# The domain layer's first rounds: an fp32 copy of half the features, quarter sums between the lows of two rounds, and the last tile's outputs in two halves

## The chip, the cores and the metric

One core of one Trainium2 chip runs the whole program. The metric is the device time of one execution in microseconds; three runs of the kernel before gave 713.1, 714.2 and 715.53 us, median 714.2. All durations below come from one profiled execution, which took 715.01 us.

## The reference

Three layers follow each other. An attention over 2 × 8 heads of 576 tokens and width 64 gives x, 1152 tokens of 512 features. A gated layer sends each token to one of eight experts (512 → 1024 → 512 with a ReLU). The domain layer, where the change lies, sends every token through all four of its experts and adds them up with weights of the token:

```python
def _moe2_ref(x, domain_probs, w1, w2):
    N, D = x.shape                      # 1152, 512
    E = w1.shape[0]                     # 4, hidden width 1024
    p = domain_probs / (domain_probs.sum(-1, keepdims=True) + 1e-09)
    out = np.zeros((N, D), dtype=np.float32)
    for e in range(E):
        h = np.maximum(x @ w1[e], 0.0)
        out += p[:, e:e + 1] * (h @ w2[e])
    return out.astype(np.float32)
```

## The kernel before

Each engine has its own list of instructions, written out by hand; semaphores in the dictionary `m` order them across engines. There is no planner: what stands ahead of an instruction in its engine's list is run ahead of it.

**Numbers as pairs.** The matmuls take fp32 numbers as a high part (fp32r, rounded by a ScalarE copy) and a low part (VectorE or GpSimd: number minus high part). A product is three passes over the pairs, `PASSES`: high × high, low weights × high moving, high weights × low moving.

**Expert stage.** Tokens are sorted by expert into slots. `tile` handles 192 slots of expert e, for e from 0 to 7, features on the partitions. On TensorE `up(ft)` computes one of eight 128-wide pieces of the hidden layer into one of four PSUM banks, `down(f)` adds a piece into four output blocks (`down_bank`, two PSUM tiles of two banks), three pieces behind. For each piece ScalarE copies the right half out, VectorE adds it (line 1100), ScalarE takes the ReLU's high part, VectorE the low part (line 1090), which TensorE waits for before `down(f)`, and before `up(ft)` uses the bank again. In these gaps ScalarE, VectorE and GpSimd split the next expert's weights. At a tile's end VectorE reduces each pair of output blocks into `y1` (line 1113, semaphore `x2_sum`), ScalarE copies it to the high part of `x2T` (line 808, `x2_hi`), and VectorE subtracts the low part (line 1116, `x2_lo`). In `x2T_part(hl, pr, col)` `pr` is the half of the features and `col` the tile's first slot, known at run time. In the last tile the three engines also split the weights of domain rounds 0 and 1.

**Domain layer.** There are 16 rounds, four per expert, each with 256 of the 1024 hidden columns. `plain_up(r)`, for rounds 0 and 1 (`PLAIN` = 2), computes six products of 384 tokens × 128 hidden columns, twelve matmuls each, into six banks `UP`. ScalarE takes the ReLU's high part (`plain_highs`, line 845), VectorE the low part (`plain_lows`, line 1172). From round 2 on `strassen_up(r)` uses seven products for eight, which needs sums of quarters of x2 (two halves of the features times two halves of the tokens), kept as pairs in `tX`. `down2(r)` multiplies round r's hidden part by its second weights, tile by tile of 128 tokens, six matmuls each, into two banks in turn; VectorE's `add_y` weighs and adds them into `acc`, and TensorE waits for tile n − 2's add (`y2_added`) before it starts tile n. TensorE's order is round 0, round 1, `down2(0)`, then `strassen_up(r + 1)` and `down2(r)` in turn.

**The quarter sums before.** They need x2 itself, of which only the pair is kept. GpSimd's `x_sums(x)` adds high and low for half x of each quarter's tokens, four instructions of 576 elements per partition (line 608), into `x_sum`. VectorE's `t_sums` (line 1185) makes four subtractions in place, ScalarE's `t_highs` the high parts (line 853), `t_lows` the low ones (line 1192). `x_sum` holds one half at a time, so `x_sums(1)` waits for four low parts of half 0 (`t_lo`). `T_WORK` says after which low of rounds 0 and 1 (n from 0 to 11) VectorE does which part; the last low parts stand between the first adds of `add_y(0)`. GpSimd's list is `x_sums(0)`, the low part of round 1's second weights (`second_low(1)`), `x_sums(1)`, and then `first_low(r)` and `second_low(r)` of each round: four sums of weight quarters, two subtractions for the first weights, one for the second. Before round 0 VectorE also computes each token's shares of the four experts (lines 1154 to 1163, six small instructions).

Of the kernel before, what the change touches and what calls it, by code (L numbers as in the profile page):

```python
# [62 lines left out]
def moe_chain_kernel(nc, q, k, v, s, wg, w1, w2, dp, u1, u2, out):  # L63
# [8 lines left out]
    with ExitStack() as ctx:  # L72
# [85 lines left out]
        x2T = [sb(f"x2T{c}", [P, KD, SLOTS], F32R) for c in "hl"]  # L158

        with ExitStack() as b:  # L160
            x_rows = sb("x_rows", [ROWS_T, 2, DM], F32, b)
            xT = sb("xT", [P, KD, 2, TOK], F32R, b)
            h1T = sb("h1T", [P, LAG + 1, 2, TOK], F32R, b)
            h1_right = sb("h1_right", [P, 2, TOK], F32, b)
            y1 = sb("y1", [P, KD, TOK], F32, b)

        acc = sb("acc", [P, N // P, DM], F32)
        spare = sb("spare", [P, 8, SEVENTH], F32)
        x_sum = spare[:, :, :].rearrange("p (k c) n -> p k c n", c=2)
# [82 lines left out]

        def strassen(r):
            return max(0, r - PLAIN)
# [39 lines left out]
        def x2_quarter(hl, k, x):  # L294

            d, h = divmod(k, 2)
            return x2T[hl][:, 2 * d:2 * d + 2, h * HALF_N + x * SEVENTH:h * HALF_N + (x + 1) * SEVENTH]

# [209 lines left out]
        def _(pool):  # L508
# [139 lines left out]
            x_sums(0)  # L648
            second_low(1)
            x_sums(1)  # L650
# [13 lines left out]
        def _(act):  # L664
# [123 lines left out]
            def tile(t, col, more="", last=False, split=None):  # L788
# [17 lines left out]
                for pr in range(2):  # L806
                    act.wait_ge(m[more + "x2_sum"], t * 2 + (pr + 3))
                    sc.activation(x2T_part(0, pr, col), y1[:, 2 * pr:2 * pr + 2, :], ACT.Copy).then_inc(m[more + "x2_hi"], 1)
# [40 lines left out]
            def t_highs(x):  # L849

                for n, k in enumerate((0, 1, 3, 2)):
                    act.wait_ge(m["t_step"], x * 4 + n + 1)
                    sc.activation(t_part(0, k, x), x_sum[:, k, :, :], ACT.Copy).then_inc(m["t_hi"], 1)

            def strassen_highs(r):

                if r == PLAIN:
                    act.wait_ge(m["t_lo"], 8)
# [12 lines left out]
            plain_highs(0, lambda n: t_highs(0) if n == 5 else None)  # L871
# [12 lines left out]
        def _(dve):  # L884
# [292 lines left out]
            def t_sums(x, half_):  # L1177
# [3 lines left out]
                for n, (out_, a_, b_) in enumerate(((k11, k12, k11), (k12, k22, k12), (k22, k22, k11), (k21, k21, k22))):  # L1181
                    if n // 2 == half_:
                        if n > 0:
                            dve.wait_ge(m["t_step"], x * 4 + n)
# [412 lines left out]
```

## Time and profile before

| | |
|---|---|
| profiled execution | 715.01 us, of which 713.3 us span from first to last instruction |
| median of three runs | 714.2 us |
| busy in the span | TensorE 674.8 us (95%), VectorE 473.5, ScalarE 308.2, GpSimd 286.3 |
| expert stage | about 158 to 313.5 us |
| round 0, round 1, `down2(0)` | from 316.2, 330.2 and 342.7 us |
| first Strassen round | from 364.35 us |

In the rows below PE is TensorE's matmuls, PEld its weight loads, DVE VectorE, ACT ScalarE, POOL GpSimd, in this order where a row lists them all; PEclk is the granted clock as a share of 2.4 GHz. A row's first two numbers are its start and its length in microseconds; a matmul's successor is issued before it ends, so the distance of two starts is what a matmul costs. L1516 is line 1516 of the kernel. A time in brackets is how long the engine had been idle, with what released it.

### The profile page before, as it was taken

How to read it: one execution, taken by the hardware profiler on the slowest of the kernel's cores; microseconds unless marked ns; L12 is line 12 of the kernel's file. 1: busy time of each engine (PE TensorE's matmuls, PEld its weight loads, DVE VectorE, ACT ScalarE, POOL GpSimd, SP SyncE). 2: the span in 40 equal slices, each digit the busy share in tenths (PEclk: the TensorE clock that was granted, in tenths of full speed). 3: DMA queues.
4: the chain of work that ended last, by engine and by line, in shares of the span. 5: the costliest groups of instructions: out<-in, count | busy, mean ns of one | idle time of the engine just before them, and what ended most of it. 6: DMA issues, size and time to landing. Idle time of an engine off the chain costs nothing.

```text
span 713.3 us, 13087 instructions
## 1 busy us (share of the span) xinstructions
PE 674.8 (95%) x4656; PEld 608.6 (85%) x4657; DVE 473.5 (66%) x1169; ACT 308.2 (43%) x772; POOL 286.3 (40%) x279
## 2 busy tenths in 40 slices
PE   6899999978999999989699999999999999999996
PEld 5677777768999999989588899889988998899885
DVE  4677877656888888865755665566557654765474
ACT  2777777505777777623312332233223322332220
POOL 4557665443222221221805423542355235523514
PEclk9999999989999999999899999999999999999999
DMA  7826344337777778620101101210111011100003
GB/s 196 228 51 195 97 127 131 145 110 223 242 237 250 236 234 251 208 88 15 41 6 60 35 26 60 59 36 26 59 60 47 18 56 60 58 13 19 1 1 132
DMA packets 54859, 73.73 MB, mean 103 GB/s; under 512 B 33936, under 2 KB 33936, under 8 KB 54288
## 3 DMA queue, kind: packets, MB, share of 16 engines
q1 hardware_dynamic: 53040, 66.58, 31.2%
q0 software_dynamic: 1584, 5.15, 2.0%
q10 hardware_dynamic: 176, 1.22, 0.5%
q8 instruction: 36, 0.59, 0.3%
q14 instruction: 23, 0.19, 0.1%
HBM read 65.38 MB, written 7.55 MB: 102 GB/s over the span
## 4 chain that ended last, share of the span: by engine, by line
PE 85%; DVE 3%; POOL 3%; issue 3%; DMA 2%; SPq 2%; ACT 1%; DVEq 0%; POOLq 0%; ACTq 0%
PE wide L1561 27%; PE bank L1531 16%; PE wide L1453 6%; PE wide L1531 6%; PE bank L1439 6%; PE bank L1375 4%; PE bank L1357 4%; PE wide L1309 4%; PE wide L1455 3%; PE bank L1441 3%; PE bank L1340 2%; DMA stages<-in_moe_w 1%; PE bank L1516 1%; POOL x_slots L587 1%; PE wide L1314 1%
## 5 line engine op out<-in xcount | busy, mean ns | idle before, releaser
L1249 DVE SCALAR_TENSOR_TENSOR acc<-wide,p,acc 128x512 f32<-128x512 f32 x135 | 101.4, 751 | 72.7 <-PE wide L1561 72.7
L571 POOL TENSOR_TENSOR bias<-cum_bc,cum_col 64x64 f32<-64x64 f32 (+4 forms) x80 | 56.9, 719 | 42.9 <-ACT probs L711 35.3
L1561 PE MATMUL wide<-wr0h,hT0h 128*128 128x512 f32 x144 | 57.6, 400 | 6.1 <-DVE acc L1247 6.1
L643 POOL TENSOR_TENSOR wr1l<-stages,wr1h 128x1024 fp32r<-128x1024 f32 x8 | 19.2, 2397 | 107.5 <-ACT wr1h L786 107.5
L643 POOL TENSOR_TENSOR wr0l<-stages,wr0h 128x1024 fp32r<-128x1024 f32 x7 | 16.8, 2398 | 102.4 <-ACT wr0h L786 102.4
L1561 PE MATMUL wide<-wr0h,hT0l 128*128 128x512 f32 x144 | 57.2, 397 | 0.0
L1561 PE MATMUL wide<-wr0l,hT0h 128*128 128x512 f32 x144 | 57.0, 396 | 0.0
L1561 PE MATMUL wide<-wr1h,hT1l 128*128 128x512 f32 x144 | 56.1, 390 | 0.0
L1561 PE MATMUL wide<-wr1h,hT1h 128*128 128x512 f32 x144 | 56.1, 390 | 0.0
L1561 PE MATMUL wide<-wr1l,hT1h 128*128 128x512 f32 x144 | 56.0, 389 | 0.0
L946 DVE CUSTOM_DVE_ANT_0 bias<-wide,bias 64x64 f32<-64x64 f32 (+4 forms) x80 | 38.6, 484 | 19.7 <-POOL bias L571 11.4
L711 ACT ACTIVATE probs<-bias,neg_max 64x64 f32<-64x64 f32 (+4 forms) x80 | 44.4, 557 | 12.0 <-DVE neg_max L946 10.8
L861 ACT ACTIVATE spare<-bank 128x288 f32<-128x288 f32 x28 | 11.5, 411 | 76.6 <-PE bank L1531 76.6
L596 POOL TENSOR_TENSOR w_odd<-stages,w_odd 128x1024 fp32r<-128x1024 f32 x8 | 19.2, 2399 | 54.9 <-ACT w_odd L764 50.3
L1453 PE MATMUL wide<-h1T,w_even 128*128 128x384 f32 x128 | 40.2, 372 | 0.3 <-DVE h1T L1090 0.3
L1074 DVE TENSOR_TENSOR w_odd<-stages,w_odd 128x1024 fp32r<-128x1024 f32 x24 | 32.3, 1347 | 11.4 <-ACT w_odd L764 11.4
L1439 PE MATMUL bank<-xT,w_even 128*128 128x384 f32 x128 | 38.0, 360 | 1.3 <-DVE xT L1067 1.3
L1453 PE MATMUL wide<-h1T,w_odd 128*128 128x384 f32 x128 | 38.6, 361 | 0.0
L1561 PEld LDWEIGHTS wide<-wr0h,hT0h 128*128 128x128 f32 x144 | 27.7, 192 | 12.5 <-DVE acc L1247 6.9
L1439 PE MATMUL bank<-xT,w_odd 128*128 128x384 f32 x128 | 37.9, 359 | 0.0
L764 ACT ACTIVATE w_odd<-stages 128x1024 fp32r<-128x1024 f32 x32 | 33.9, 1061 | 7.4 <-DMA stages<-in_moe_w 7.4
L1375 PE MATMUL bank<-pT,v_nat 128*64 128x128 f32 (+1 forms) x480 | 34.3, 278 | 0.0
(311 smaller groups left out, 2192.2 us busy)
## 6 DMA issues: line engine op xcount, KB each, us to landing
stages<-in_moe_w SPq DMA_DIRECT2D x96, 512.0 KB, 4.4
cum_bc<-cum_dram SPq DMA_DIRECT2D x3, 1152.0 KB, 8.2
x_rows<-x_slots SPq DMA_DIRECT2D x7, 384.0 KB, 4.2
q_nat<-in_q SPq DMA_DIRECT2D x16, 128.0 KB, 2.7
k_nat<-in_k SPq DMA_DIRECT2D x16, 128.0 KB, 4.0
v_nat<-in_v SPq DMA_DIRECT2D x16, 128.0 KB, 2.6
cum_bc<-cum_dram ACTq DMA_DIRECT2D x1, 1152.0 KB, 7.0
x_dram<-x_nat SPq DMA_DIRECT2D x1, 1024.0 KB, 6.2
```

What stands on the lines that cost most here:

```text
L571: g.tensor_tensor(bias[u % BIASES][0:R, 0:K], cum_bc[0:R, bass.ds((4 * odd + 2 * pl + hh) * S, K)], cum_col[0:R, i, bass.ds(it * 4 + (2 * ...
L643: g.tensor_tensor(wr[r % 2][1][:, W2AT:ROUND_W], stage[slot], wr[r % 2][0][:, W2AT:ROUND_W].bitcast(F32), ALU.subtract).then_inc(m["w2_lo" ...
L711: sc.activation(probs[hh][i][0:R, 0:K], bias[b][0:R, 0:K], ACT.Exp, scale=-1.0, bias=neg_max[b][0:R, :], accum_out=sums[0:R, bass.ds(it * ...
L764: sc.activation(w_hi[par][:, u * PIECE:(u + 1) * PIECE], stage[u % 4][:, :], ACT.Copy).then_inc(m["hi_done"], 1)
L946: ve.tensor_tensor_reduce(out=scored, in0=score_view(hh, R, K), in1=scored, scale=-1.0, scalar=3.0e38, op0=ALU.add, op1=ALU.min, accum_out ...
L1074: ve.tensor_tensor(w_lo[par][:, c], stage[u % 4][:, :], w_hi[par][:, c].bitcast(F32), ALU.subtract).then_inc(lo_done[u % 4], 1)
L1249: ins = ve.scalar_tensor_tensor(out=acc[:, t, :], in0=y, scalar=p_, in1=acc[:, t, :], op0=ALU.mult, op1=ALU.add)
L1375: last = te.matmul(bank[2 + u % 2][h_ * D:(h_ + 1) * D, 0:R], v_nat[pl][:, j, h_ * D:(h_ + 1) * D], pT[h_][u % 2][:, j * R:(j + 1) * R], s ...
L1439: te.matmul(up_bank(ft), w1_of(w_hi[par], kk, ft * P, P), xT[:, kk, :, :].rearrange("p a k -> p (a k)"), start=(kk == 0), stop=False, skip ...
L1453: te.matmul(down_bank(dt), w_rows[0], h1T[:, f % (LAG + 1), :, :].rearrange("p a k -> p (a k)"), start=(f == 0), stop=False, skip_group_ch ...
L1531: last = te.matmul(UP[bk + x][:, 0:SEVENTH], wr[r % 2][st][:, w_], moving, start=(fresh and c == 0 and i == 0), stop=(c == 1 and i == 2), ...
L1561: last = te.matmul(half[2 + n % 2], hT[r % 2][st][:, b_, t * P:(t + 1) * P], wr[r % 2][mv][:, W2AT + b_ * DM:W2AT + (b_ + 1) * DM], start= ...
```

## The change

- *fp32 copy.* The reduces of the expert tiles write the first half of the features into a new buffer `x2`, which stays, and the second half into the place of the low part of `x2T`, from which the low part is then computed in place. `y1` is gone. `x_sum` has its own place, under the buffers of the expert stage.
- *Quarter sums.* The quarters of the first feature half are parts of `x2`. GpSimd adds only those of the second, two instructions of 1152 elements; then four subtractions (`t_sum`), four high parts (`t_high`) and four low parts (`t_low`) of 1152 elements stand between the lows and highs of rounds 0 and 1. `add_y(0)` has nothing between its adds.
- *Round 0.* `first_up` starts with the first half of the features, in all six banks, high moving parts only, as soon as these are there, and then does the second half and the low moving parts product by product.
- *Last tile.* After `down(5)` TensorE does pieces 6 and 7 for the first two output blocks, then for the other two.
- *Shares.* VectorE computes them ahead of tile 6.

```diff
-            y1 = sb("y1", [P, KD, TOK], F32, b)
+            x2 = sb("x2", [P, 2, SLOTS], F32, e_stack)
+            x_sum = sb("x_sum", [P, 2, 2, HALF_N], F32, e_stack)
...
+        def y_part(pr, col):
+            return x2[:, :, bass.ds(col, TOK)] if pr == 0 else x2T_part(1, 1, col).bitcast(F32)
...
+        def x2_block(k):
+            d, h = divmod(k, 2)
+            return x2[:, :, h * HALF_N:(h + 1) * HALF_N] if d == 0 else x_sum[:, h, :, :]
...
-            def x_sums(x):
-                if x == 0:
-                    pool.wait_ge(m["x2_lo"], E1 * 2)
-                else:
-                    pool.wait_ge(m["t_lo"], 4)
-                for k in range(4):
-                    g.tensor_tensor(x_sum[:, k, :, :], x2_quarter(0, k, x).bitcast(F32), x2_quarter(1, k, x).bitcast(F32),
-                                    ALU.add).then_inc(m["x_summed"], 1)
+            def x_sums():
+                pool.wait_ge(m["x2_lo"], E1 * 2)
+                for h in (1, 0):
+                    hi, lo = (x2T[c][:, 2:4, h * HALF_N:(h + 1) * HALF_N].bitcast(F32) for c in range(2))
+                    g.tensor_tensor(x_sum[:, h, :, :], hi, lo, ALU.add).then_inc(m["x_summed"], 1)
...
-            x_sums(0)
+            x_sums()
             second_low(1)
-            x_sums(1)
...
+            def t_high(n):
+                k = (0, 1, 3, 2)[n]
+                act.wait_ge(m["t_step"], n + 1)
+                sc.activation(tX[0][:, k, :, :], x2_block(k), ACT.Copy).then_inc(m["t_hi"], 1)
+            T_HIGHS = {2: 0, 3: 1, 5: 2, 6: 3}
...
-                    ve.tensor_reduce(y1[:, 2 * pr:2 * pr + 2, :], down_pair(pr), AX.X, ALU.add).then_inc(m[more + "x2_sum"], 1)
+                    ve.tensor_reduce(y_part(pr, col), down_pair(pr), AX.X, ALU.add).then_inc(m[more + "x2_sum"], 1)
...
             for e in range(E1):
+                if e == E1 - 2:
+                    shares()
                 tile(e, expert_value(dve, off_of, e, 0, N), last=(e == E1 - 1), split=(e + 1, (e + 1) % 2) if e + 1 < E1 else None)
...
+            def t_sum(n):
+                k11, k12, k21, k22 = (x2_block(k) for k in range(4))
+                out_, a_, b_ = ((k11, k12, k11), (k12, k22, k12), (k22, k22, k11), (k21, k21, k22))[n]
+                if n > 0:
+                    dve.wait_ge(m["t_step"], n)
+                    dve.wait_ge(m["x_summed"], 1 if n < 3 else 2)
+                ve.tensor_tensor(out_, a_, b_, ALU.subtract).then_inc(m["t_step"], 1)
+            def t_low(n):
+                k = (0, 1, 3, 2)[n]
+                dve.wait_ge(m["t_hi"], n + 1)
+                ve.tensor_tensor(tX[1][:, k, :, :], x2_block(k), tX[0][:, k, :, :].bitcast(F32),
+                                 ALU.subtract).then_inc(m["t_lo"], 1)
-            T_WORK = {3: (t_sums, 0, 0), 4: (t_sums, 0, 1), 6: (t_lows, 0, 0), 7: (t_lows, 0, 1), 10: (t_sums, 1, 0), 11: (t_sums, 1, 1)}
+            T_WORK = {0: (t_sum, 0), 1: (t_sum, 1), 2: (t_sum, 2), 3: (t_low, 0), 4: (t_sum, 3), 5: (t_low, 1), 7: (t_low, 2), 8: (t_low, 3)}
...
-            add_y(0, lambda t: t_lows(1, t - 1) if t in (1, 2) else None)
+            dve.wait_ge(m["t_lo"], 4)
+            add_y(0)
...
-                for f in range(KF - LAG, KF):
-                    down(f)
+                if not last_tile or more:
+                    for f in range(KF - LAG, KF):
+                        down(f)
+                else:
+                    down(KF - LAG)
+                    for pr in range(2):
+                        for f in range(KF - LAG + 1, KF):
+                            down(f, (2 * pr, 2 * pr + 1))
...
-            pe.wait_ge(m["x2_lo"], E1 * 2)
+            def first_up():
+                pe.wait_ge(m["w1_lo"], 1)
+                pe.wait_ge(m["x2_hi"], E1 * 2 - 1)
+                for n in range(2 * CHUNKS):
+                    if n == 4:
+                        pe.wait_ge(m["x2_sum"], E1 * 2 + 1)
+                    for kk in range(2):
+                        for i in range(2):
+                            plain_matmul(0, n, kk, i, kk == 0 and i == 0, False)
+                pe.wait_ge(m["x2_hi"], E1 * 2)
+                for n in range(2 * CHUNKS):
+                    for kk in range(2, KD):
+                        for i in range(2):
+                            plain_matmul(0, n, kk, i, False, False)
+                    if n == 0:
+                        pe.wait_ge(m["x2_lo"], E1 * 2)
+                    for kk in range(KD):
+                        last = plain_matmul(0, n, kk, 2, False, kk == KD - 1)
+                    last.then_inc(m["prod"], 1)
...
-            plain_up(0)
-            plain_up(1)
+            first_up()
+            for r in range(1, PLAIN):
+                plain_up(r)
```

## Rows read from the trace of the kernel before

**Rows 1.** TensorE's waits, whole span: us in total, times, longest us.
```profile
PE wide L1561 <- DVE acc L1247: 6.1, 2, 5.4
PE bank L1516 <- DVE x2Tl L1116: 2.7, 1, 2.7
```

**Rows 2.** Stretch and length; busy us (instructions) of each engine; PEclk, DMA share, GB/s.
```profile
296.00:313.50 17.50, 17.50 (x124) 17.27 (x122) 10.68 (x23) 8.21 (x21) 0.78 (x1) 1.00 0.43 126
...
316.20:319.80 3.60, 3.57 (x12) 3.58 (x13) 3.46 (x6) 0.00 (x0) 3.55 (x3) 0.57 0.00 0
...
351.00:357.00 6.00, 6.00 (x15) 4.71 (x16) 6.00 (x5) 1.67 (x2) 4.80 (x2) 0.51 0.29 87
```

**Rows 3.** TensorE in order of time: start, length, line, output and inputs, idle before.
```profile
316.23 0.69 PE L1516 MATMUL bank<-x2Th,wr0h 128*128 128x384 f32 x1 [2.72 <-DVE x2Tl L1116]
...
318.63 0.52 PE L1516 MATMUL bank<-x2Th,wr0l 128*128 128x384 f32 x1
318.95 0.49 PE L1516 MATMUL bank<-x2Tl,wr0h 128*128 128x384 f32 x1
...
330.22 0.33 PE L1516 MATMUL bank<-x2Th,wr1h 128*128 128x384 f32 x1
...
342.70 0.39 PE L1561 MATMUL wide<-wr0h,hT0h 128*128 128x512 f32 x1
...
345.23 0.39 PE L1561 MATMUL wide<-wr0l,hT0h 128*128 128x512 f32 x1
...
364.35 0.29 PE L1531 MATMUL bank<-x2Th,wr0h 128*128 128x288 f32 x1
```

**Rows 4.** VectorE and GpSimd in order of time, rounds 0 to 2.
```profile
330.94 0.56 DVE L1172 SCALAR_TENSOR_TENSOR hT0l<-wide,hT0h 128x384 fp32r<-128x384 f32 x1
...
339.78 5.59 POOL L608 TENSOR_TENSOR spare<-x2Th,x2Tl 128x576 f32<-128x576 f32 x4 [3.16 <-DVE tXl L1192]
...
351.79 2.14 POOL L630 TENSOR_TENSOR wr0l<-stages,wr0h 128x768 fp32r<-128x768 f32 x1 [2.14 <-ACT wr0h L777]
...
352.17 2.38 DVE L1192 TENSOR_TENSOR tXl<-spare,tXh 128x576 fp32r<-128x576 f32 x1
...
354.11 2.66 POOL L636 TENSOR_TENSOR wr0l<-s_sum,wr0h 128x1024 fp32r<-128x1024 f32 x1 [0.18 <-POOL wr0l L630]
```

**Rows 5.** VectorE and ScalarE at the end of the last tile.
```profile
311.26 0.36 DVE L1090 SCALAR_TENSOR_TENSOR h1T<-bank,h1T 128x192 fp32r<-128x192 f32 x1
...
312.98 0.96 DVE L1113 TENSOR_REDUCE y<-wide 128x384 f32<-128x768 f32 x1 [1.36 <-PE wide L1455]
...
314.05 0.52 ACT L808 ACTIVATE x2Th<-y 128x384 f32 x1 [3.96 <-DVE y L1113]
```

**Rows 6.** Line 1116, its address steps: ns min/median/max, first and last start us.
```profile
L1116 DVEq FUSED_REGOPS  x16: 57/70/81, 182.8 to 315.5; - x16
```

**Rows 7.** TensorE at the start of the first expert tile.
```profile
158.16 0.44 PE L1439 MATMUL bank<-xT,w_even 128*128 128x384 f32 x1 [1.30 <-DVE xT L1067]
...
158.53 0.36 PE L1439 MATMUL bank<-xT,w_even 128*128 128x384 f32 x1
```

**Rows 8.** Lines 1192 and 1074, subtractions on VectorE: ns min/median/max, first and last start.
```profile
L1192 DVE TENSOR_TENSOR tXl<-spare,tXh x8: 743/745/2377, 335.0 to 357.3; 128x576 fp32r<-128x576 f32 x8
...
L1074 DVE TENSOR_TENSOR w_odd<-stages,w_odd x24: 1209/1224/2365, 162.3 to 292.1; 128x1024 fp32r<-128x1024 f32 x24
```

**Rows 9.** Small VectorE steps: routing, start of tile 6 (TensorE's too), shares.
```profile
148.61 0.17 DVE L1037 TENSOR_SCALAR c_eps<-c_sum 128x10 f32<-128x10 f32 x1
...
279.96 0.36 DVE L1090 SCALAR_TENSOR_TENSOR h1T<-bank,h1T 128x192 fp32r<-128x192 f32 x1
...
280.82 0.36 PE L1453 MATMUL wide<-h1T,w_even 128*128 128x384 f32 x1
...
316.09 0.17 DVE L1154 CAST token_of<-pay 128x9 int32<-128x9 f32 x1
...
320.54 0.56 DVE L1172 SCALAR_TENSOR_TENSOR hT0l<-bank,hT0h 128x384 fp32r<-128x384 f32 x1
```

More of the change, by code:

```diff
@@ L847, in plain_highs, with t_work @@
                         between(r * (2 * CHUNKS) + n)
[L849 to L853, printed above, removed]
+            def t_high(n):
[3 more added lines that the diff above has]
+            T_HIGHS = {2: 0, 3: 1, 5: 2, 6: 3}
+            def t_work(n):
+                if n in T_HIGHS:
+                    t_high(T_HIGHS[n])
             def strassen_highs(r):
-                if r == PLAIN:
-                    act.wait_ge(m["t_lo"], 8)
                 for x in range(2):
@@ L1236, in strassen_lows, with add_y @@
                     low(21, x, UP[2 + x][:, 0:SEVENTH])
-            def add_y(r, between=None):
+            def add_y(r):
                 if r > 0:
@@ L1250, in add_y @@
                     ins.then_inc(m["y2_added"], 1)
-                    if between is not None:
-                        between(t)
             plain_lows(0, t_work)
@@ L1443, in up, with down @@
                     last.then_inc(m[more + "h1_psum"], 1)
-                def down(f):
+                def down(f, blocks=range(KD)):
                     if e is not None and f % 2 == 0:
@@ L1450, in down @@
                         pe.wait_ge(m[more + "x2_sum"], t * 2 + 2)
-                    for dt in range(KD):
+                    for dt in blocks:
                         w_rows = [w2_of(w[par], f)[:, dt * P:(dt + 1) * P] for w in (w_hi, w_lo)]
@@ L1501, in _, with plain_matmul @@
                 tile(e, e % 2, e, last_tile=(e == E1 - 1))
-            pe.wait_ge(m["x2_lo"], E1 * 2)
+            def plain_matmul(r, n, kk, i, first, last):
+                c, b_ = divmod(n, 2)
+                st, mv = PASSES[i]
+                at = ((0, 1), (3, 2))[b_][kk // 2] * BLOCK + kk % 2 * P
+                return te.matmul(UP[n][:, 0:CHUNK], wr[r % 2][st][:, at:at + P], x2T[mv][:, kk, c * CHUNK:(c + 1) * CHUNK],
+                                 start=first, stop=last, skip_group_check=True)
@@ L1505, in plain_up @@
             def plain_up(r):
                 pe.wait_ge(m["w1_lo"], r + 1)
[L1508 to L1518 removed]
+                for n in range(2 * CHUNKS):
+                    if r > 0:
+                        pe.wait_ge(m["h2_lo"], h2s(r - 1) + n + 1)
+                    for kk in range(KD):
+                        for i in range(len(PASSES)):
+                            last = plain_matmul(r, n, kk, i, kk == 0 and i == 0, kk == KD - 1 and i == 2)
+                    last.then_inc(m["prod"], 1)
@@ L1540, in strassen_up @@
                 if r == PLAIN:
-                    pe.wait_ge(m["t_lo"], 8)
+                    pe.wait_ge(m["t_lo"], 4)
                 alone(pe)
```

77 lines of the change are left out of this document (27 added, 50 removed).

## The prediction

> **What bounds the kernel now.** I read TensorE's list of waits first. In the stretch that the change touches it holds two entries: 5.4 us before a matmul of `down2` that waits for VectorE's `acc`, and 2.7 us before the first matmul of `plain_up`, which waits for the last low part of x2 [rows 1]. (The 6.1 us of the first entry hold a second, short wait of 0.7 us.) Then the stretches by engine: after each of the two waits TensorE ran at half clock, 0.57 and 0.51 granted, where the tiles before ran at 1.00 [rows 2]. Last the order of TensorE's instructions [rows 3], which gives what both stalls cost in all.
>
> *First stall.* The last expert matmul ends at 316.23 − 2.72 = 313.51. Round 1 of the domain layer begins at 330.22 and takes 12.48 us for its 72 matmuls, 0.173 each. Round 0 has 72 such matmuls as well and could have ended 12.48 us after 313.51, at 325.99: 4.2 us are lost, 2.7 to the wait and 1.5 to matmuls 0.32 us apart at 1.2 GHz.
>
> *Second stall.* `down2(0)` begins at 342.70 and the next round's products at 364.35: 21.65 us. Its 54 matmuls run 0.230 us apart when nothing holds them (11 steps from 342.70 to 345.23), 12.42 us: 9.2 us are lost. The chain behind it is seen on POOL and VectorE: GpSimd's second four sums run from 339.78 to 345.37 [rows 4], and only then can VectorE build the second half of the quarter sums, which stand ahead of the adds that free the two PSUM banks of `down2`. TensorE is the bound on both sides, so both losses lie on the path; together 13.4 us, the most that the change can take away here.
>
> **The change part by part.**
>
> *Outputs of the last tile in halves.* The first reduce starts 0.53 us before TensorE's end, the time of two output blocks [rows 3, 5]. Two more blocks now go behind it, so it can start near 312.43. Its matmuls want the last `h1` low part, ready at 311.26 + 0.36 = 311.62 [rows 5]; they would be issued at about 311.65, so that cover is gone to the last 0.05 us, and any delay of that low part now moves the whole chain one for one. The reduce takes 0.96 us; it writes at a moving column, for which the queue computes an address (0.07 us where the trace has it, [rows 6]). The copy to the high part starts 0.11 us after the reduce (312.98 + 0.96 to 314.05) and takes 0.52. That gives 312.50, 313.45, 313.60, 314.12, and with a little more than those 0.11 us for the next semaphore `first_up` starts at 314.3 in place of 316.23. TensorE is idle for 0.8 us. Bounds: idle 0 (−0.8) if the copy is not what it waits for, 2.7 if it still meets all low parts.
>
> *Round 0 in two passes.* The same 72 matmuls: 24 on the first half of the features (4.16 us, to 318.46), then eight per product. The second half's high part and the low parts come one reduce and one copy later, before 316.3, so they are covered by two microseconds. The clock: a gap of 1.30 us earlier in the trace was followed by matmuls of 0.44 and then 0.36 us, the full-speed value [rows 7]; after 2.7 and 5.4 us it fell [rows 1, 2]. With 0.8 us I take the full clock, and keep the 1.5 us of the old start as the other end. Products end 1.39 us apart from 319.85 to 326.78, and round 1 starts at 326.78 in place of 330.22: 3.4 us earlier.
>
> The Trainium skill, TensorE: Matmul & The Clock Gate, section "A second HAM failure mode: psum-queue depth-cycling", speaks against this step: a kernel that went through PSUM banks on each iteration let the clock swing between its levels. Here the expert stage changes its bank every other matmul at a granted 1.00 [rows 2], so the trace does not bear it out; by the rule `first_up`, which visits six banks twice, would run at the low level (a rival below).
>
> *fp32 copy and fewer sums.* The eight GpSimd sums of 1.40 us (5.59 for four, [rows 4]) become two of twice the width, 2.7 each, done by about 321.5; the second four, which held VectorE until 345.4, are gone. VectorE keeps eight subtractions twice as wide in place of sixteen. A 576-wide one takes 0.745, a 1024-wide one 1.224 [rows 8]; by that slope 1152 cost 1.36. They stand between the lows, so the question is room. The lows of round 0 can start 0.72 us after their product has been issued (330.94 against 330.22, [rows 3, 4]): from 320.57 on, and the last of round 1, which ends at 326.78 + 12.48 = 339.26, at 339.98. In these 19.4 us VectorE has eleven lows of 0.56 and eight subtractions of 1.36, 17.1 in all: 2.3 us of room. After the last low the first add has to end before the third tile of `down2` is issued at 339.26 + 2 × 1.38 = 342.0; it takes 0.74 us, so 0.7 us more are free. Against these 3.0 us stand waits for GpSimd: a VectorE subtraction of 2.38 us beside a GpSimd one of 2.14 ended 0.6 us after that one [rows 4], so it stood still until GpSimd was done. GpSimd's work in this time is the rest of the sums (0.8 us at most), `second_low(1)` (2.7 at most, as its neighbour) and the four sums of `first_low(2)`. Were VectorE to stand still through all of these it would lose some 6 us and be 3 us late; if each meets at most the instruction in progress, 2.8 us, and nothing is late. I take nothing, since instructions on VectorE also overlap a little at their edges, and keep 3 us for the range.
>
> The new waits: ScalarE's `t_high` waits for a subtraction queued one product earlier on VectorE, and behind it stand the highs that TensorE needs only one round later, 6 us on. GpSimd's `first_low(2)` no longer waits for `t_lo`; ScalarE still gives it the high parts after round 1's last product, near 341, and its two subtractions, which took from 351.79 to 356.77 [rows 4], then end near 346, before `strassen_up(2)` wants them at 339.26 + 12.42 = 351.7. No DMA moves; the stage buffers come free earlier, not later.
>
> *Sum so far.* The Strassen rounds start at 351.7 in place of 364.35: −12.7 us.
>
> *The shares, moved ahead of tile 6.* After the last tile they took 4.45 us (316.09 to 320.54), beside GpSimd's sums [rows 9]. Off the path there, they gain nothing by leaving. In tile 6 GpSimd has nothing to do; a 10-column step of the routing took 0.17 us there and its like, and six in a row cost about 1.2 us. What is queued behind: the tile's first adds and lows, for which TensorE's first `down` waits. That low ended at 279.96 + 0.36 = 280.32 and the matmul was issued at 280.82 [rows 9]: 0.5 us of slack, of which the new address steps (two reduces, two subtractions, 0.07 each) take 0.28. So TensorE waits 1.2 + 0.28 − 0.5 = 1.0 us once, and as it is never idle afterwards in this stage, the microsecond stays. Ends: 0.6 without address steps, 4.2 if the six cost what they cost after the last tile. I take 1.0, by the nearer row, since GpSimd is idle there. At the other tile ends 0.28 is less than 0.5: nothing.
>
> *Total.* −12.7 + 1.0 = −11.7. The profiled execution took 715.01 us (span 713.3): it would take 703.3. It lies 0.8 above the median of the runs, 714.2, so the forecast is **702.5 us**, with 701.3 to 703.7 as its own range.
>
> **The rivals.**
>
> *VectorE becomes the wait* (0.15). The eight wide subtractions run late, TensorE waits at the third tile of `down2(0)`. For it: only 3.0 us of room, and one blocked instruction showed 2.38 us. Against it: GpSimd has too little to do to block more than half of them. Up to 3 us late, and if the gap is long enough half clock again (2.8 us were lost so after the second stall: 14 steps in 6.0 us where 3.2 would do): 703.5 to 708, middle 705.5.
>
> *The early start does not come* (0.05): the last `h1` low part or the copy is late and TensorE starts with round 0 as before, at half clock. The 3.4 us stay lost: 705.9.
>
> *Round 0 at half clock throughout* (0.04), because `first_up` comes back to each of six banks in two passes, after a gap in which the clock may have fallen. The expert stage's full clock with as many bank changes speaks against it. 72 matmuls at 0.32 in place of 0.173 cost 10.6 us: 713.1, no change that shows.
>
> *Slower* (0.04): the expert tiles pay. Reduces into the long buffers, a subtraction in place and more address steps lengthen VectorE's chain at all seven tile borders, where the slack is 0.5 us. It decides from 11.7 / 7 = 1.7 us of stall per border, 2.2 us of delay: 714.5 and more. Against it: the subtraction into the same rows took no longer for that (the address step 0.07), and adds in place exist already.
>
> **How the numbers follow.** Forecast 0.72, the rivals 0.15, 0.05, 0.04, 0.04. Faster by over 0.3% (2.1 us, what a measurement of this kernel can tell): the first three, 0.92; within it 0.04; slower 0.04. The range goes from the full 13.4 us regained and no share paid (700.8, with 0.4 for the runs' scatter) to most of the VectorE case: 700.4 to 707.0.
>
> **What would show it.** In the new trace: a wait of about 0.8 us before the first matmul of `first_up` and a granted clock of 1.00 behind it; one new wait near 1 us on a low part of `h1` in tile 6; 12.5 us for each plain round; no gap over 1 us in `down2(0)`, with its 54 matmuls in 12.4 us; GpSimd's two sums done before the second product's low. It is wrong if VectorE's last `t_low` ends after round 1's last product, if the clock falls in round 0, or if all tile borders show waits.

## The result, and the profile after

The changed kernel took 702.99 us (median of four runs, 701.45 to 705.37) beside 714.87 for the kernel before on the same chip (713.1 to 717.9): a ratio of 0.9849, with a 95% interval of 0.9822 to 0.9876. The forecast was 702.5. The profiled execution is the slowest of the four, 705.37 us with a span of 703.6.

TensorE's list of waits for the whole span, in the changed kernel (us in total, times, longest). The two long entries of [rows 1] are gone; 0.8 is left of the one. Two small ones are new in the stages shown here, the 0.9 at line 1465 and the one on GpSimd's `wr1l`; the 0.7 at line 1465, on the first expert tile, was 0.3 in the kernel before.

```profile
PE wide L1465 <- issue: 0.9, 1, 0.9
...
PE bank L1526 <- ACT x2Th L814: 0.8, 1, 0.8
PE wide L1465 <- DVE h1T L1100: 0.7, 1, 0.7
...
PE bank L1572 <- POOL wr1l L643: 0.3, 1, 0.3
```

The stretches by engine (start:end, length, then as there) answer to [rows 2]. Round 0, round 1 and `down2(0)` each have one row; the column after the five engines is the granted clock as a share of 2.4 GHz, 1.00 in all three, where the kernel before shows 0.57 behind its first stall and 0.51 behind its second. GpSimd (fifth) is busy for 4.24 us of `down2(0)`, and nobody waits for it there.

```profile
317.06:329.63 12.57, 12.56 (x73) 12.57 (x73) 7.60 (x11) 4.88 (x8) 5.32 (x2) 1.00 0.00 1
329.63:342.11 12.48, 12.48 (x74) 12.48 (x73) 11.68 (x12) 5.90 (x9) 8.16 (x5) 1.00 0.13 43
342.11:354.39 12.28, 12.28 (x55) 10.14 (x55) 6.57 (x9) 2.17 (x3) 4.24 (x2) 1.00 0.15 45
```

TensorE in order of time answers to [rows 3]: the wait in tile 6, the first matmul of `first_up`, of round 1, of `down2(0)`, and of the first Strassen round.

```profile
283.40 0.41 PE L1465 MATMUL wide<-h1T,w_even 128*128 128x384 f32 x1 [0.94 <-issue]
...
317.07 0.41 PE L1526 MATMUL bank<-x2Th,wr0h 128*128 128x384 f32 x1 [0.75 <-ACT x2Th L814]
...
329.63 0.33 PE L1526 MATMUL bank<-x2Th,wr1h 128*128 128x384 f32 x1
...
342.11 0.39 PE L1602 MATMUL wide<-wr0h,hT0h 128*128 128x512 f32 x1
...
354.39 0.29 PE L1572 MATMUL bank<-x2Th,wr0h 128*128 128x288 f32 x1
```

From such rows the span can be cut at TensorE's own starts. A: start of the expert tiles to the start of tile 6. B: from there to the end of the last expert matmul. C: from there to the first Strassen product. D: the rest. C holds both stalls, and the change's gain can only be there; B holds the shares that were moved.

| kernel (profiled execution) | before A | A | B | idle before round 0 | C | D | span |
|---|---|---|---|---|---|---|---|
| before | 158.16 | 118.11 | 37.24 | 2.72 | 50.84 | 348.95 | 713.3 |
| after | 158.78 | 118.96 | 38.58 | 0.75 | 38.07 | 349.21 | 703.6 |
| before, again | 158.66 | 116.34 | 37.58 | 2.71 | 51.00 | 349.0 | 712.6 |
| after, again | 157.90 | 118.64 | 39.34 | 0.75 | 38.10 | 349.2 | 703.2 |

(B and C meet at the start of round 0 less the idle time before it: 317.07 − 0.75 = 316.32 in the kernel after.) C fell by 12.77 us. Against it stand 0.62 before A, 0.85 in A, 1.34 in B and 0.26 in D, which leave the 9.7 us by which the spans differ. How much of those is the change is what the first experiments ask.

### The profile page after: what moved, and what is told of

It reads as the page before. It is cut to its first block, busy times and chain, and to the rows that moved or that the text cites. A ratio compares the mean times of both kernels' runs of the same rounds, so it can differ in the third digit from the quotient of the medians.

```text
span 703.6 us, 13086 instructions
## 1 busy us (share of the span) xinstructions
PE 669.9 (95%) x4656; PEld 604.4 (86%) x4657; DVE 465.2 (66%) x1161; ACT 306.5 (44%) x768; POOL 282.1 (40%) x273
## 3 DMA queue, kind: packets, MB, share of 16 engines
q10 hardware_dynamic: 176, 1.22, 0.5%
## 4 chain that ended last, share of the span: by engine, by line
PE 87%; POOL 3%; issue 2%; DMA 2%; SPq 2%; DVE 2%; ACT 1%; POOLq 0%; ACTq 0%; DVEq 0%
PE wide L1602 26%; PE bank L1572 16%; PE wide L1465 6%; PE wide L1572 6%; PE bank L1451 6%; PE bank L1387 5%; PE bank L1369 4%; PE wide L1321 4%; PE wide L1467 3%; PE bank L1453 3%; PE bank L1526 2%; PE bank L1352 2%; DMA stages<-in_moe_w 1%; POOL x_slots L597 1%; PE wide L1526 1%
## 5 line engine op out<-in xcount | busy, mean ns | idle before, releaser
L1602 PE MATMUL wide<-wr0h,hT0h 128*128 128x512 f32 x144 | 56.1, 390 | 0.0
L956 DVE CUSTOM_DVE_ANT_0 bias<-wide,bias 64x64 f32<-64x64 f32 (+4 forms) x80 | 38.6, 484 | 21.0 <-POOL bias L581 12.5
L717 ACT ACTIVATE probs<-bias,neg_max 64x64 f32<-64x64 f32 (+4 forms) x80 | 44.5, 557 | 12.6 <-DVE neg_max L956 11.4
L1221 DVE TENSOR_TENSOR spare<-bank,spare 128x288 f32<-128x288 f32 x28 | 12.8, 458 | 32.0 <-PE bank L1572 32.0
```

The source lines that it names most:

```text
L717: sc.activation(probs[hh][i][0:R, 0:K], bias[b][0:R, 0:K], ACT.Exp, scale=-1.0, bias=neg_max[b][0:R, :], accum_out=sums[0:R, bass.ds(it * ...
L956: ve.tensor_tensor_reduce(out=scored, in0=score_view(hh, R, K), in1=scored, scale=-1.0, scalar=3.0e38, op0=ALU.add, op1=ALU.min, accum_out ...
L1602: last = te.matmul(half[2 + n % 2], hT[r % 2][st][:, b_, t * P:(t + 1) * P], wr[r % 2][mv][:, W2AT + b_ * DM:W2AT + (b_ + 1) * DM], start= ...
```

## The experiments

My theory was the prediction's: C gives back about 12.7 us in two parts that add up, the early start with the full clock behind it (3.4) and the second stall (9.2); the shares cost one microsecond in tile 6; A is scatter. The rivals: tiles that pay at their borders, a clock that is lost for another reason than the idle time, and a VectorE with no room.

**The shares after the last tile again.**

```
-                if e == E1 - 2:
-                    shares()
                 tile(e, ...)
+            shares()
```

> The changed kernel with the six share instructions back behind the last tile. Theory (the shares cost 1.1 us on the path in tile 6 and would cost nothing after the last tile, where VectorE is idle for 4.65 us in the changed kernel): the wait of 0.94 us before the first down of tile 6 goes, the shares take some 4.5 us beside GpSimd's two sums and end by 323.3, before the first low of round 0 can start; span shorter by 1.0 to 1.1 us, about 701.9 us in median against 703.0 of the changed kernel. Rival A (the tile-6 wait has another cause, the longer chain of reduces): the wait stays, time as the changed kernel. Rival B (the shares delay the first low and the whole chain of wide subtractions behind it): a wait appears in the third tile of the first down2, and nothing is gained.

Measured: 701.32 us, ratio 0.9837 (0.9813 to 0.9862). The wait in tile 6 is gone, B is 37.60 and C 38.07, unchanged. VectorE's rows after the last tile:

```profile
317.86 0.17 DVE L1160 CAST token_of<-pay 128x9 int32<-128x9 f32 x1
317.93 0.18 DVE L1161 TENSOR_REDUCE p_sum<-pay 128x9 f32<-128x36 f32 x1
318.15 2.58 DVE L1163 TENSOR_SCALAR p_inv<-p_sum 128x9 f32<-128x9 f32 x1
320.76 0.21 DVE L1165 RECIPROCAL p_sum<-p_inv 128x9 f32<-128x9 f32 x1
321.01 2.35 DVE L1167 TENSOR_TENSOR p_inv<-p_sum,pay 128x9 f32<-128x9 f32 x1
323.40 0.20 DVE L1169 TENSOR_TENSOR p<-pay,p_inv 128x36 f32<-128x36 f32 x1
323.52 0.55 DVE L1187 SCALAR_TENSOR_TENSOR hT0l<-bank,hT0h 128x384 fp32r<-128x384 f32 x1
```

The shares stretch over 5.7 us here, two of their steps held beside GpSimd's sums, and cost TensorE nothing: in the kernel after VectorE sat idle for 4.65 us ahead of the first low of round 0. That low does come right behind them, 7.28 us behind the round's start in place of 6.35, and VectorE's idle time ahead of round 1's last low falls from 1.52 to 1.01 us; the room bears it. In tile 6 they stood ahead of work for which TensorE was waiting:

```profile
281.52 0.20 DVE L1169 TENSOR_TENSOR p<-pay,p_inv 128x36 f32<-128x36 f32 x1
282.18 0.63 DVE L1110 TENSOR_TENSOR bank<-bank,h_right 128x192 f32<-128x192 f32 x2 [0.46 <-issue]
282.94 0.36 DVE L1100 SCALAR_TENSOR_TENSOR h1T<-bank,h1T 128x192 fp32r<-128x192 f32 x1
```

That is the kernel after. Its low part ends at 283.30, 2.66 us after the last subtraction of the tile before (280.08 + 0.56); without the shares it is 1.22 us (280.22 + 0.56 to 282.00). So they delay it by 1.44 us, of which 0.46 is idle time of VectorE that the profile puts to no releaser. TensorE's matmul stood at 282.44 in this experiment, 0.44 behind the low part: 1.44 − 0.44 = 1.0.

The 0.46 us are a step of VectorE's queue. Each tile begins with the load of its first slot's number (`expert_value`, line 237), which in the kernel after stands behind the shares. In the rows below DVEq is that queue; they give ns min/median/max, then the first and last start, for the kernel after and then for this experiment:

```profile
L237 DVEq TENSOR_LOAD <-off_of x1: 304/304/304, 281.5 to 281.5; - x1
```

```profile
L237 DVEq TENSOR_LOAD <-off_of x1: 301/301/301, 280.2 to 280.2; - x1
```

In both kernels the add starts about 0.7 us after the load (282.18 and 280.88). Without the shares the load runs beside the last subtraction of the tile before (280.22 to 280.78) and isn't seen; each of the last four shares waits for the step before it, so with them the load comes only when the sixth has been issued (281.52), and most of it is idle time. That a load placed ahead of the shares would be hidden again is not shown: no run has it.

**The last low part ahead of the second half of the outputs.** On top of the shares' old place, the last tile runs all its outputs in two halves, and VectorE takes the third early low part behind the last `h1` low part.

```
-                    if last and not more and ft in (3, 5, 7):
+                    if last and not more and ft in (3, 5):
...
+                if last and not more:
+                    early_low(2)
...
-                    down(KF - LAG)
                     for pr in range(2):
-                        for f in range(KF - LAG + 1, KF):
+                        for f in range(KF - LAG, KF):
                             down(f, (2 * pr, 2 * pr + 1))
```

> Shares back behind the last tile, and in the last tile the low part of the last hidden piece goes ahead of the low part of round 1's weights, so that TensorE can do pieces 5, 6 and 7 of the first two output blocks before the other two. Theory (the idle 0.75 us before round 0 is the chain reduce, copy, semaphore behind the first two blocks): the first reduce starts 0.57 us earlier against TensorE's end, the idle time falls from 0.75 to about 0.2 us, time 0.55 us below the kernel with only the shares back, about 701.3. Rival (VectorE's weight subtraction now stands ahead of the first reduce and makes it late): idle time unchanged at 0.75 or longer, no gain.

Measured: 701.85 us, ratio 0.9845 (0.9821 to 0.9870); idle before round 0 0.18, C 37.51.

```profile
313.59 0.41 PE L1527 MATMUL bank<-x2Th,wr0h 128*128 128x384 f32 x1 [0.18 <-ACT x2Th L814]
```

The mechanism holds: C is 0.56 us shorter than with the shares back alone. The time doesn't tell it: in the same set of runs the two kernels' medians differ by half a microsecond the other way, and each of them scatters over 3.6 us and more.

**Both kernels again.** Unchanged, to see which stages repeat.

> The changed kernel once more, as it is. Its traces settle how much of a stage's length is scatter: from the first expert matmul to the first of tile 6 it took 118.96 us in the profiled execution against 118.11 of the kernel before, where the code is the same but for the reduces' address and the address steps. Theory (scatter of the row loads): lengths between 118.0 and 119.0 us, not tied to the kernel. Rival (the address steps make the tile borders late): 118.9 us or more in every kernel with the new reduces. Time 703.0 us in median.

> The kernel before once more, as it is, for a second trace of it: its stretch from the first expert matmul to the first of tile 6 took 118.11 us, first stall 4.2 us, second stall 9.2 us. Theory (scatter): the stretch varies by up to 1 us between executions of one kernel, while the two stalls come out within 0.3 us again. Rival (the change's address steps lengthen the tiles): again 118.1 us here, and 118.9 in the kernels with the change.

Measured: after 704.07 us (702.3 to 706.98), ratio 0.9872 (0.9845 to 0.99) to a before of 713.42; before 714.31 in one run. The table above has their stages. C repeats within 0.2 us in both kernels. A doesn't, and by more than the 1 us that I expected: 118.11 and 116.34 before, 118.96 and 118.64 after, and over the kernels that carry the new reduces it goes from 115.26 to 119.59, with the same code in the stage. What comes and goes is on the border of the first tiles, an indirect load by the waits of the kernel after, read over the expert tiles:

```profile
PE bank L1438 <- DMA x_rows<-x_slots: 2.1, 1, 2.1
```

A version with the same tiles (two_more, below) shows in the same stretch

```profile
PE bank L1443 <- DMA x_first<-x_dram,first_id: 0.3, 1, 0.3
```

So the 0.62 and 0.85 us ahead of tile 6 are not shown to be the change's. The borders can also be read by themselves, in the four tiles from the start of tile 1 to the start of tile 5, where TensorE waits for nothing (before, then after; columns as in [rows 2]):

```profile
181.55:257.05 75.50, 75.50 (x547) 75.50 (x545) 64.22 (x113) 55.44 (x112) 18.88 (x9) 1.00 0.79 246
```

```profile
182.71:258.20 75.49, 75.49 (x546) 75.49 (x545) 63.92 (x113) 55.15 (x112) 19.90 (x9) 1.00 0.76 247
```

The four tiles take the same time to 0.01 us, so the new reduces and address steps have no fixed cost at their borders; the rival of paying tiles, which needed 1.7 us at each, is out. Over all twelve profiled executions the stretch goes from 75.49 to 76.19 us; the four longer ones, by 0.3 to 0.7 us in tile 1, are of kernels with the new reduces, so an occasional cost there can't be excluded.

**Round 0 whole.** The old first wait (all low parts of x2) and the old order of round 0, the rest as after.

```
-            first_up()
-            for r in range(1, PLAIN):
+            pe.wait_ge(m["x2_lo"], E1 * 2)
+            for r in range(PLAIN):
```

> The changed kernel with round 0 as before: plain_up(0), which waits for the last low part of x2. Theory (the early start is worth the idle time and the clock): TensorE idle about 2.5 us before round 0, granted clock near 0.6 behind it, round 0 takes 14.0 us in place of 12.56; in all 3.2 us more than the changed kernel, about 706.2. Rival A (idle time alone): clock stays at 1.00, 1.8 us more, 704.8. Rival B (products that come 2.08 us apart from the start leave VectorE more room, and the early start is partly paid back in the first down2): less than 1 us more.

Measured: 708.95 us, ratio 0.9911 (0.9877 to 0.9945). Idle 2.50 us, then a round at a mean granted clock of 0.88 that takes 14.18 us in place of 12.57; C is 41.42, 3.35 more.

```profile
321.02 0.44 PE L1526 MATMUL bank<-x2Th,wr0h 128*128 128x384 f32 x1 [2.50 <-DVE x2Tl L1126]
```

```profile
321.00:335.18 14.18, 14.16 (x72) 14.16 (x73) 9.70 (x10) 4.57 (x7) 5.25 (x2) 0.88 0.00 1
```

The first fence is TensorE's first matmul, the second the whole round: 1.75 us of the step is idle time and 1.6 the clock behind it. The time as a whole, 708.95, is 2.7 above the 706.2 that I expected: besides the 3.35 us of C, this kernel's profiled execution is 1.2 us later at the start of the expert tiles and 1.0 longer in A and B together than the one of the kernel after, where the kernels don't differ.

**The last tile's outputs whole.** The early start kept, the two halves undone.

```
-                    down(KF - LAG)
-                    for pr in range(2):
-                        for f in range(KF - LAG + 1, KF):
-                            down(f, (2 * pr, 2 * pr + 1))
+                    for f in range(KF - LAG, KF):
+                        down(f)
```

> The changed kernel with the last tile's pieces 6 and 7 over all four output blocks in turn, as before; round 0 still starts with the first half of the features. Theory: the first reduce starts 0.57 us later against TensorE's end, idle 1.3 us in place of 0.75, the clock stays at 1.00 as after the 1.30 us gap at the first expert tile; 0.55 us more, about 703.5. Rival (a gap of 1.3 us at this place already brings half clock): 1.5 us more on top, 705.0 or above.

Measured: 704.08 us, ratio 0.9849 (0.9818 to 0.9879), C 38.66.

```profile
317.26 0.41 PE L1520 MATMUL bank<-x2Th,wr0h 128*128 128x384 f32 x1 [1.32 <-ACT x2Th L814]
```

```profile
317.25:329.84 12.59, 12.58 (x73) 12.59 (x73) 7.32 (x11) 4.87 (x8) 5.32 (x2) 1.00 0.01 1
```

Idle 1.32 us and still the full clock. The two halves are thus worth 0.6 us of C, and waiting for one high half alone in place of all low parts gives most of the early start.

**The sums alone, and the early start alone.** The first kernel is the one after with the shares back, the outputs whole and round 0 whole. The second is the kernel before with the two halves and `first_up`, and with its old quarter sums left as they were; of its edit only the call is shown here.

```
-            plain_up(0)
+            first_up()
             plain_up(1)
```

> Only the fp32 copy and the new quarter sums: round 0, the last tile's order and the shares as in the kernel before. Theory (the sums are worth the whole second stall, 9.2 to 9.4 us, and the first stall stays at 4.2): first down2 takes 12.3 us without a gap, round 0 starts 2.7 us after the last expert matmul at half clock; ratio to the kernel before about 0.987, some 705.5 us. Rival (the wide subtractions need the early start to find room on VectorE, and the shares in front make them later): a wait of 1 to 3 us in the first down2, ratio 0.990 to 0.994.

> The kernel before with only the other part of the change: round 0 in two passes and the last tile's outputs in two halves; sums, buffers and shares as before. Theory (the two parts add up, because all steps of the old quarter sums hang on products that now come 3.4 us earlier): idle 0.75 us before round 0 and full clock, second stall again about 9.2 us; from the last expert matmul to the first Strassen product 47.4 us against 50.84 before and 38.07 after the whole change; ratio to the kernel before 0.995. Rival (GpSimd's eight sums start no earlier than before and set the end of the chain): the second stall grows by up to 3.4 us, the stretch stays near 50.5 us, no gain.

Measured: the sums alone 706.77 us, ratio 0.9896 (0.9865 to 0.9927; 0.987 expected), C 41.71; the early start alone 710.13, ratio 0.9935 (0.9909 to 0.9960), C 47.41. From the 50.84 of before that is −9.13 and −3.43, together −12.56; both at once gave −12.77. The parts add up. In the second kernel `down2(0)` still takes 21.73 us, and the same chain as before stands behind it: GpSimd's second four sums, and TensorE waiting for `acc` again.

```profile
335.90 5.59 POOL L608 TENSOR_TENSOR spare<-x2Th,x2Tl 128x576 f32<-128x576 f32 x4 [3.17 <-DVE tXl L1192]
```

```profile
347.11 0.79 PE L1590 MATMUL wide<-wr0h,hT0h 128*128 128x512 f32 x1 [5.37 <-DVE acc L1247]
```

So the second stall doesn't hang on when round 0 starts. Nor does it hang on the clock inside it. In this kernel the clock was back at 1.00 from 3 us after the wait on, where the kernel before ran at 0.51 for 6 us [rows 2], and TensorE only waited longer for the next `acc`:

```profile
354.94 0.50 PE L1590 MATMUL wide<-wr0h,hT0h 128*128 128x512 f32 x1 [1.88 <-DVE acc L1247]
```

The kernel before waits 0.69 us there, and the two stalls are as long to 0.1 us: VectorE's chain sets the length.

**How much room VectorE has.** The same wide subtraction, two or four times more, ahead of the last `t_low`; what they write is read by nothing.

```
+                    if n == 8:
+                        for i in range(2):          # 4 in the other kernel
+                            dve.wait_ge(m["t_step"], 4 + i)
+                            ve.tensor_tensor(w_odd[:, 15104:16256], ..., ALU.subtract).then_inc(m["t_step"], 1)
```

> The changed kernel with two more subtractions of 1152 elements on VectorE ahead of the last low part of the quarter sums (2.8 us; they write where nothing reads). Theory (spare time of VectorE is 1.5 us before the last low of round 1 plus 0.7 us before the first add must be done): TensorE waits 0.5 to 1.0 us at the third tile of the first down2, full clock, +0.6 us in that stretch. Rival A (VectorE has no room left, as the forecast's rival had it): 2.5 us or more of wait, with half clock behind it. Rival B (room of several microseconds): no wait at all.

> The changed kernel with four more subtractions of 1152 elements on VectorE ahead of the last low part of the quarter sums (5.7 us). Theory (each microsecond beyond the 2.2 us of room is a microsecond of wait at the third tile of the first down2; two more cost 0.8 us there): a wait of 3.2 to 3.7 us, and half clock behind it as behind the waits of 2.5 to 5.4 us, another 1.5 to 2.8 us; from the last expert matmul to the first Strassen product 43.0 to 44.5 us against 38.07. Rival (the clock stays): 41.7 us.

Measured, one run each: 703.62 and 711.16 us. With two, TensorE waits 0.51 us for `acc` and C is 0.80 longer, where 0.5 to 1.0 and 0.6 were expected. With four the wait is 4.91 us and C 44.90, where 3.2 to 3.7 and 43.0 to 44.5 were expected: a miss. First two more, then four more, TensorE:

```profile
343.05 0.50 PE L1607 MATMUL wide<-wr0h,hT0h 128*128 128x512 f32 x1 [0.51 <-DVE acc L1265]
```

```profile
348.88 0.79 PE L1607 MATMUL wide<-wr0h,hT0h 128*128 128x512 f32 x1 [4.91 <-DVE acc L1265]
```

With four more, VectorE and GpSimd:

```profile
337.87 6.03 DVE L1216 TENSOR_TENSOR w_odd<-x_sum,tXh 128x1152 fp32r<-128x1152 f32 x4
343.82 2.96 DVE L1205 TENSOR_TENSOR tXl<-x_sum,tXh 128x1152 fp32r<-128x1152 f32 x1
```

```profile
342.56 3.00 POOL L637 TENSOR_TENSOR wr0l<-stages,wr0h 128x768 fp32r<-128x768 f32 x1 [2.66 <-ACT wr0h L783]
345.74 3.24 POOL L643 TENSOR_TENSOR wr0l<-s_sum,wr0h 128x1024 fp32r<-128x1024 f32 x1 [0.18 <-POOL wr0l L637]
```

With two more, `t_low` is done at 340.95 and GpSimd's low parts of the next weights start at 341.13: they miss each other, and take 1.35 on VectorE, 1.85 and 2.40 on GpSimd. With four more they meet, `t_low` takes 2.96 and GpSimd's steps 3.00 and 3.24. The 1.6 us that `t_low` loses so is what my expectation lacked. In this kernel VectorE, once late enough to meet GpSimd's next work, gets later by that too. The clock fell behind the wait as well (start:end and columns as in [rows 2]):

```profile
348.88:353.00 4.12, 4.12 (x11) 3.30 (x12) 1.36 (x2) 0.00 (x0) 0.10 (x1) 0.59 0.00 0
```

## Why the prediction was right, step by step

*The early start.* Idle 0.8 us forecast, 0.75 measured. The chain has the forecast's spacing: the first reduce starts 1.01 us ahead of TensorE's end (forecast 1.01), the copy follows it by 0.13, the first matmul the copy by 0.15. The cover that I called gone to the last 0.05 us was gone: that last low part of `h1` ends at 314.31 and its matmul starts at 314.36.

```profile
313.95 0.36 DVE L1100 SCALAR_TENSOR_TENSOR h1T<-bank,h1T 128x192 fp32r<-128x192 f32 x1
315.31 0.96 DVE L1123 TENSOR_REDUCE x<-wide 128x768 f32 x1 [1.00 <-PE wide L1467]
```

```profile
314.36 0.44 PE L1465 MATMUL wide<-h1T,w_odd 128*128 128x384 f32 x1
```

```profile
316.40 0.52 ACT L814 ACTIVATE x2Th<-x  x1 [3.62 <-DVE x L1123]
```

(VectorE, TensorE, ScalarE of the kernel after.)

*Round 0 at the full clock.* 12.56 us at 1.00, forecast 12.5. At this place the runs go by the idle time: in the eight profiled executions with 0.18 to 1.32 us of it the two passes over six banks ran at 1.00 throughout, and in the four with 2.50 to 2.77 us the clock fell to 0.50 in the old single pass. The order of the matmuls is not the reason, for round 1 runs in the old order at 1.00. But the reason that the forecast gave is weaker than its outcome. It took the full clock from one gap of 1.30 us [rows 7]. That gap, at the start of the first expert tile, is 1.30 or 1.31 us long in all twelve profiled executions; the clock stayed at 1.00 behind it in eight and was at 0.50, at once or within 1.5 us, in four. One of these four is the kernel before, profiled again (first matmul, then the stretch behind it, columns as in [rows 2]):

```profile
158.66 0.69 PE L1439 MATMUL bank<-xT,w_even 128*128 128x384 f32 x1 [1.31 <-DVE xT L1067]
```

```profile
158.66:162.00 3.34, 3.33 (x13) 3.34 (x13) 0.37 (x1) 0.33 (x1) 2.42 (x4) 0.50 0.51 162
```

In just these four TensorE's list of waits also has one for `x_first`, 0.17 to 0.75 us, some 2 us earlier. A wait of 2.01 us in the first tile of the kernel with four more subtractions was followed by 1.00:

```profile
179.69 0.44 PE L1470 MATMUL wide<-h1T,w_even 128*128 128x384 f32 x1 [2.01 <-DVE h1T L1100]
```

So the length of one gap doesn't settle what the clock does behind it, and that [rows 7] pointed the right way was in part luck; what decides stays open.

The section "A second HAM failure mode: psum-queue depth-cycling" of the Trainium skill, TensorE: Matmul & The Clock Gate, puts the swings of its kernel down to short idle times between groups of matmuls while it goes through the banks. It doesn't say that changes of bank by themselves cost the clock, so the forecast's reading of it as a rule against `first_up` went too far. Here the 72 matmuls of the two passes took 12.56 us without such idle time, and no run of this case has banks changed with it.

*The second stall.* 9.2 us forecast, 9.13 by the sums alone, and `down2(0)` 12.28 for 12.42. A wide subtraction takes 1.34 (1.36 forecast from two other widths), the two sums of GpSimd 5.32 (5.4).

*VectorE's room.* Forecast: 3.0 us, of which at most 2.8 are lost to GpSimd. The rows of the kernel after that settle it, VectorE and then GpSimd:

```profile
330.97 1.34 DVE L1199 TENSOR_TENSOR x_sum<-x_sum 128x1152 f32<-128x1152 f32 x1
332.23 0.55 DVE L1187 SCALAR_TENSOR_TENSOR hT0l<-wide,hT0h 128x384 fp32r<-128x384 f32 x1
332.70 3.32 DVE L1205 TENSOR_TENSOR tXl<-x,tXh 128x1152 fp32r<-128x1152 f32 x1
...
336.88 1.65 DVE L1205 TENSOR_TENSOR tXl<-x_sum,tXh 128x1152 fp32r<-128x1152 f32 x1
...
342.83 0.56 DVE L1187 SCALAR_TENSOR_TENSOR hT1l<-wide,hT1h 128x384 fp32r<-128x384 f32 x1 [1.52 <-ACT hT1h L851]
343.80 0.75 DVE L1260 TENSOR_SCALAR acc<-wide,p 128x512 f32<-128x512 f32 x1 [0.41 <-PE wide L1602]
```

```profile
332.40 2.41 POOL L650 TENSOR_TENSOR wr1l<-stages,wr1h 128x1024 fp32r<-128x1024 f32 x1 [8.24 <-ACT wr1h L792]
```

One subtraction stood still behind a GpSimd step (3.32 in place of 1.34), one lost 0.3: 2.3 us, close to the bound. Left were 1.52 and 0.41 us of idle time, and 0.3 more: the first add ends at 344.55, and TensorE issues the third tile of `down2` at 344.87. That is 2.25 us of room after the losses, where the forecast's worst case left 0.2 (3.0 less 2.8). The difference is the edge that I mentioned and didn't count: a low of 0.55 us is followed after 0.46, a subtraction of 1.34 after 1.27, and over eleven and eight of them that is 1.6 us. The two extra subtractions agree roughly: they took 3.24 us and left TensorE waiting for 0.51, so some 2.7 us were taken up. The forecast's answer, that nothing is late, held; its sum of the room came out too small by the 1.6 us and the 0.5 by which the losses fell short of the bound.

*The shares.* 1.0 forecast, 1.0 measured, but by other parts. I had 1.2 for the steps, 0.28 for address steps and 0.5 of slack. The address steps hardly show (the slack without the shares is still 0.44), and in their place stand the 0.46 us behind the shares in which VectorE's queue loads the tile's slot number, a term that the forecast didn't have; the idle time is there in all six profiled executions that have the shares in tile 6. So the sum came out right because its errors nearly cancel: 1.48 was forecast for steps and addresses together, and 0.98 for the steps and 0.46 for the load were measured. TensorE's wait is 0.93 or 0.94 us in all six, while B as a whole scatters: 38.47 to 39.34 with the shares in tile 6, 37.24 to 38.09 without. And GpSimd does have work in tile 6, against the forecast's words: 2.40 us each from 276.97 and from 288.44 in the kernel after, with the shares in between.

*What was a little off.* D is 0.15 to 0.3 us longer in every kernel with the new sums than in those with the old (349.15 to 349.28 beside 348.95 to 349.0). All nine profiled executions with the new sums have a wait of 0.2 to 0.3 us on `wr1l`, in the same late round (at 567.25 in the kernel after), and the three with the old sums have none. In that round GpSimd sits idle for 0.61 us before the four sums of `first_low`, where all other rounds from `first_low(3)` on, and all of them with the old sums, have 0.30. I had not followed that weight; why GpSimd starts late there stays open. And the forecast set the profiled execution and the median apart by a fixed 0.8 us (here the profiled one lies 2.4 above), while executions of one kernel differ by up to 7.5 us (703.75 to 711.27 for the one with round 0 whole): the time that fits so well, 702.99 for 702.5, is partly luck; the stage lengths are what was right.

*A better version.* The shares in their old place: its median, 701.32, is below that of the kernel after in the same set of runs, 704.07, but the intervals of the ratios (0.9813 to 0.9862 and 0.9845 to 0.99) still touch. By the stages it is 1.0 us better in B, and with the last low part ahead another 0.56 in C.

## What to carry to other kernels

Ask what the waiting instruction reads first, and wait for that alone: half an operand's high part was enough to start a round, and here it saved the idle time and the slow matmuls behind it. Move small work to where its engine sits idle, not to where its engine has little to do: the shares cost 1.0 us ahead of a low part that TensorE needed within half a microsecond, and nothing where they took 5.7. Where an engine's room is counted from durations, count from start to start: in a packed queue that was 1.6 us in 19, more than half of the room that was forecast.

## What the runs showed of the hardware

- Idle time of TensorE and the clock behind it, in these kernels: round 0 ran at 1.00 after 0.18 to 1.32 us (eight executions); after 2.50 us the clock fell (0.88 over the round, 14.16 us for 72 matmuls), and after 4.91 us too (0.59 over the next 4.1 us). Other gaps go either way: 1.3 us at the first expert tile kept 1.00 in eight executions and not in four, and 1.88 us (the early start alone, at 354.94) and 2.01 us (four more, at 179.69) were followed by 1.00.
- A number that an engine's queue loads at run time takes 0.30 us for the load, and the engine's next instruction starts 0.7 us after the load does; beside a subtraction of 0.56 us that was hidden, and behind a chain of short steps it was 0.46 us of idle time.
- VectorE and GpSimd hold each other, both ways. A subtraction of 1.34 us that began 0.3 us into a GpSimd step of 2.41 ended 1.21 us behind that step: it stood still until GpSimd was done, and then ran. With four more, GpSimd's step began in the middle of a run of subtractions and took 3.00 in place of 1.85; the next subtraction began inside it and ended 1.22 us behind it (2.96); and GpSimd's next step, begun inside that one, took 3.24 in place of 2.40. They take turns, and each waits out the other's instruction. The Trainium skill, SBUF — State Buffer, section "SBUF: two separate sides", has the one that starts first hold a shared pair of ports for its whole instruction, where a VectorE step with two inputs in SBUF meets a GpSimd step that reads SBUF; these traces agree (3.32 and 2.96 us in place of 1.34, 3.00 and 3.24 in place of 1.85 and 2.40). What I had not expected is that two queues that ran late into each other here went on doing so for three instructions in a row.
- Even a step of nine columns is held: line 1163 takes 0.17 us in tile 6 and 2.58 beside GpSimd's sums. Not every step is: the reciprocal of nine columns next to it took 0.21 us there, and 0.22 in tile 6.
